# The output projection and the second token layer laid out by tokens, without transposes, the 64-token tail as plain products

### What is the reference?

```python
# attention with a causal window of 64: q, k, v (4, 8, 576, 64) -> x (4, 576, 512)
h = np.maximum(x @ w_in, 0.0)                    # (512 -> 1024)
u, v = (h[..., :512], h[..., 512:])
v_n = (v - mean(v)) / np.sqrt(var(v) + 1e-06)
v_s = np.einsum('ts,bsd->btd', w_spatial, v_n) + b_spatial[None, :, None]
x = (u * v_s) @ w_out                            # y: (4, 576, 512)

h = np.maximum(x.transpose(0, 2, 1) @ w_tok1, 0.0) @ w_tok2   # 576 -> 256 -> 576 tokens
u = x + h.transpose(0, 2, 1)
h2 = np.maximum(u @ w_ch1, 0.0) @ w_ch2          # 512 -> 1536 -> 512
out = u + h2
```

### What was edited?

`y` is computed with the tokens on the partitions, in five units (four of 128 tokens, one of 64), each 512 columns wide: the gated values are the stationary operand and `w_out` the moving one. Its accumulator is then already in the layout that the first token layer needs, and the transposes `t` are gone. ScalarE copies each unit to rows in `uy` (the tail to `gate`) and splits off the high part. `b` likewise takes five units with `w_tok2` stationary. Now the rows are stored as they stand, and the 32 x 32 turns serve the store for the channel layers.

```diff
 FIRST_PE, LOOP_PE, EPILOGUE_PE (the loop):
-        "g00 S0 S1 + g10 + S2 S3 g20 + g30 + g01 + g11 + g21 + g31 + y00 S4 V0 V1 + y10 + y20 + y30 + y01 S5 V2 "
-        "t0 S6 + y11 + y21 + y31 + S7 t1 V3 t2 t3 t4 S8 V4 a0 a1 a2 v0 a3 a4 V5 V6 + v1 + b00 b10 b20 b30 b01 V7 "
-        "V8 b11 b21 b31 v2 + v3 + v4 + u00 + u10 + u20 + u30 + u01 + u11 + u21 + u31 +").split()
+        "g00 S0 S1 + g10 + S2 S3 g20 + g30 + g01 + g11 + g21 + g31 + y0 S4 V0 V1 + y1 + S5 V2 y2 S6 + y3 + S7 V3 "
+        "y4 + S8 V4 a0 a1 a2 a3 v0 a4 V5 V6 + v1 + b0 b1 V7 V8 b2 b3 b4 v2 + v3 + v4 + u00 + u10 + u20 + u30 + "
+        "u01 + u11 + u21 + u31 +").split()
...
-            def project(b, x, part):
-                m, h = halved(x)
-                acc = take_acc(("y", b, x)) if part == 0 else ps[:, BANK_OF["y", b, x], :]
+            def project(b, t, part):
+                acc = take_acc(("y", b, t)) if part == 0 else ps[:, BANK_OF["y", b, t], :]
                 for i in range(KG)[2 * part:2 * part + 2]:
...
-                    if m == 0:
-                        pe.wait_ge(gate_lo, GATE_LO["gl", b, 10 * i + h])
-                    ins = product(acc[:, 0:HALF], [w_out_s[:, s, i, m * P:(m + 1) * P] for s in range(2)],
-                                  [xhl[:, s, i, both[h]] for s in range(2)], i == 0, i == KG - 1)
+                    if t in (0, 2):
+                        pe.wait_ge(gate_lo, GATE_LO["gl", b, 10 * i + (t > 0)])
+                    ins = product(acc[0:rows(t), :], [xhl[:, s, i, toks(t)] for s in range(2)], [w_out_s[:, s, i, :] for s in range(2)], i == 0, i == KG - 1)
...
-            def y_transposes(b, t):
-                acc = take_acc(("t", b, t))
-                for m in range(KD):
-                    if t in (0, 2):
-                        pe.wait_ge(*unit_free(("y", b, 10 * m + (t > 0))))
-                    ins = pe.transpose(acc[0:rows(t), m * P:(m + 1) * P], uy3[:, m, toks(t)], ident[:, :])
-                ins.then_inc(acc_full, 1)
...
-            def second_token_layer(b, x):
-                m, h = halved(x)
-                acc = take_acc(("b", b, x))
+            def second_token_layer(b, t):
+                acc = take_acc(("b", b, t))[0:rows(t), :]
                 for c in range(KT):
...
-                    ins = product(acc[:, 0:HALF], [t1o[:, s, c, m * P:(m + 1) * P] for s in range(2)],
-                                  [tok2_s[:, s, c, both[h]] for s in range(2)], c == 0, c == KT - 1)
+                    ins = product(acc, [tok2_s[:, s, c, toks(t)] for s in range(2)], [t1o[:, s, c, :] for s in range(2)], c == 0, c == KT - 1)
...
             def relu_u(b, x):
                 m, h = halved(x)
                 if b > 0:
-                    act.wait_ge(u2_stored[m], 16 * b)
-                    act.wait_ge(u2_turned, KD * (b - 1) + m + 1)
+                    for t in u_tiles(x):
+                        act.wait_ge(rows_stored[t], 16 * b)
+                        apart(act)
+                        act.wait_ge(u2_turned, U2_TURNED["ut", b - 1, t])
+                        apart(act)
...
+            def y_out(b, t):
+                act.wait_ge(gate_f, max(GATE["sm", b, 10 * m + h] for m in range(KD) for h in range(2) if t in u_tiles(10 * m + h) + [NT - 1]))
+                if t == NT - 1:
+                    apart(act)
+                    act.wait_ge(gate_lo, max(GATE_LO["gl", b, 10 * m + 1] for m in range(KD)))
+                act.wait_ge(*unit_full(("y", b, t)))
+                act.activation(y_rows[t], ps[0:rows(t), BANK_OF["y", b, t], :], ACT.Copy)
+
+            def y_high(b, t):
+                act.wait_ge(*unit_full(("y", b, t)))
+                act.activation(vn[0:rows(t), 0, t, :], ps[0:rows(t), BANK_OF["y", b, t], :], ACT.Copy).then_inc(yt_hi, 1)
...
+            def residual(b, t):
+                dve.wait_ge(*unit_full(("b", b, t)))
+                dve.tensor_tensor(y_rows[t], ps[0:rows(t), BANK_OF["b", b, t], :], y_rows[t], ALU.add).then_inc(acc_dve, 1)
+
+            def turn_residual(b, t):
+                dve.wait_ge(*unit_free(("b", b, t)))
+                if t < NT - 1:
+                    apart(dve)
+                    dve.wait_ge(*unit_full(("b", b, NT - 1)))
+                dve.transpose(turn_at[t], y_rows[t]).then_inc(u2_turned, 1)
...
-                if kind == "sr":
-                    sp.wait_ge(u2_turned, KD * b + x + 1)
-                    for i in range(4):
-                        sp.dma_start(rows_dram[b * S:(b + 1) * S, x * P + 32 * i:x * P + 32 * i + 32].rearrange("(j p) n -> p j n", p=32),
-                                     turn_at[x][32 * i:32 * i + 32, :].rearrange("p (j n) -> p j n", n=32)).then_inc(rows_stored[x], 16)
+                if kind == "st":
+                    sp.wait_ge(u2_turned, U2_TURNED["ut", b, x])
+                    for i in range(rows(x) // 32):
+                        at = b * S + x * P + 32 * i
+                        sp.dma_start(u2_dram[:, at:at + 32].rearrange("(j c) n -> c j n", c=32),
+                                     turn_at[x][32 * i:32 * i + 32, :].rearrange("c (j n) -> c j n", n=32)).then_inc(u2_stored[x], 16)
```

More of the change, by code:

```diff
@@ L74, in bass_attention_gmlp_mixer_kernel @@
     FIRST_ACT = (
-        "gh00 e0 gh10 e1 e2 gh20 gh30 e3 gh01 gh11 yy00 yy10 yy20 o0 gh21 gh31 yy30 e4 th0 o1 yy01 th1 e5 yy11 "
-        "yy21 yy31 e6 th2 o2 o3 th3 o4 e7 th4 e8 ah0 ah1 o5 o6 vr0 vr1 o7 vh0 o8 vr2 vh1 vr3 vt4 vh2 vr4 vh3 uu00 "
-        "uu10 uu20 vh4 uu30 uu01 uu11 uu21 uu31").split()
+        "gh00 e0 gh10 e1 e2 gh20 gh30 e3 gh01 gh11 o0 gh21 gh31 e4 yc0 th0 e5 o1 yc1 th1 yc2 th2 e6 o2 yc3 th3 "
+        "yc4 o3 th4 e7 o4 e8 ah0 ah1 o5 o6 vr0 vr1 o7 vh0 o8 vr2 vh1 vr3 vt4 vh2 vr4 vh3 uu00 uu10 uu20 vh4 uu30 "
+        "uu01 uu11 uu21 uu31").split()
     LOOP_ACT = (
-        "e0 e1 gh00 gh10 e2 gh20 gh30 gh01 gh11 e3 e4 yy00 yy10 yy20 gh21 gh31 o0 yy30 e5 yy01 o1 yy11 th0 yy21 "
-        "e6 yy31 th1 o2 th2 th3 e7 th4 o3 e8 o4 ah0 o5 o6 ah1 vr0 vr1 o7 vh0 o8 vr2 vh1 vt4 vh2 vr3 uu00 vr4 uu10 "
-        "vh3 uu20 uu30 vh4 uu01 uu11 uu21 uu31").split()
+        "e0 e1 gh00 gh10 e2 gh20 gh30 gh01 gh11 e3 e4 gh21 yc0 th0 gh31 o0 o1 yc1 th1 e5 o2 yc2 th2 e6 yc3 th3 "
+        "o3 e7 yc4 th4 o4 e8 ah0 o5 o6 ah1 vr0 vr1 o7 vh0 o8 vr2 vh1 vt4 vh2 vr3 uu00 vr4 uu10 vh3 uu20 uu30 vh4 "
+        "uu01 uu11 uu21 uu31").split()
     EPILOGUE_ACT = (
-        "gh00 gh10 gh20 gh30 ae0 gh01 xe0 gh11 yy00 xe1 yy10 yy20 gh21 gh31 xe2 yy30 xe3 yy01 th0 th1 xe4 yy11 "
-        "yy21 xe5 yy31 we0 th2 th3 th4 ae1 xe6 ah0 ah1 pc0 he0 pc1 pc2 he1 he2 he3").split()
+        "gh00 gh10 gh20 gh30 ae0 gh01 xe0 gh11 xe1 gh21 gh31 xe2 yc0 th0 xe3 yc1 th1 xe4 yc2 th2 xe5 yc3 th3 we0 "
+        "yc4 th4 ae1 xe6 ah0 ah1 pc0 he0 pc1 pc2 he1 he2 he3").split()
     PROLOGUE_DVE = (
@@ L89, in bass_attention_gmlp_mixer_kernel @@
     FIRST_DVE = (
[4 rows of a table removed]
-        "vl2 va4 vn3 vs4 kt0 vn4 vl3 ut3 kt1 vl4").split()
[4 rows of a table added]
+        "vn3 vs4 kt0 vn4 vl3 ut3 ut4 kt1 vl4").split()
     LOOP_DVE = (
         "qt0 qt1 qt2 m0 qt3 m1 qt4 r0 m2 r1 pt0 sa00 sm00 sa10 qt5 gl00 sm10 pt1 sa20 gl10 sa30 sm20 sm30 gl20 "
[3 rows of a table removed]
-        "vl4").split()
[2 rows of a table added]
+        "vo4 vs1 te2 te3 vl0 te4 ut0 ut1 vs2 vn1 vn2 ut2 vl1 kt0 vl2 va4 vs3 kt1 vn3 vs4 ut3 ut4 vn4 vl3 vl4").split()
     EPILOGUE_DVE = (
         "sa00 sm00 gl00 sa10 sm10 gl10 sa20 sm20 sa30 gl20 as0 sm30 xs0 gl30 sa01 sa11 sm01 gl01 sm11 sa21 gl11 "
-        "sa31 xs1 sm21 sm31 xs2 gl21 gl31 as1 xs3 tl0 tl1 tl2 tl3 tl4 al0 al1 te00 cs0 te10 te20 te30 te01 cs1 "
-        "dh0 te11 dh1 dh2 cs2 te21 te31 dh3 ut0 ut1 ut2 ut3").split()
+        "sa31 xs1 sm21 sm31 xs2 gl21 gl31 as1 tl0 xs3 tl1 tl2 tl3 tl4 al0 al1 cs0 te0 te1 dh0 te2 cs1 dh1 "
+        "te3 dh2 cs2 te4 dh3 ut0 ut1 ut2 ut3 ut4").split()
     PROLOGUE_POOL = (
@@ L141, in order_of @@
         return todo
-    WHOLE = ("v", "u", "g", "y", "b")
+    WHOLE = ("v", "u", "g", "y")
     AHEAD = ("kt",)
-    BACK = ("g", "y", "t", "a", "b", "sa", "sm", "gh", "gl", "yy", "th", "tl", "ah", "al", "te", "ut")
+    BACK = ("g", "y", "a", "b", "sa", "sm", "gh", "gl", "yc", "th", "tl", "ah", "al", "te", "ut")
     PE_ORDER, ACT_ORDER, DVE_ORDER, POOL_ORDER = (order_of(e) for e in ("PE", "ACT", "DVE", "POOL"))
@@ L161, in bass_attention_gmlp_mixer_kernel @@
     for kind, b, x, part in PE_ORDER:
-        if kind in ("v", "u", "g", "y", "t", "b", "w") and part == 0 or (kind, x) == ("a", 0):
+        if kind in ("v", "u", "g", "y", "b", "w") and part == 0 or (kind, x) == ("a", 0):
             for c in range(KT if kind == "a" else 1):
@@ L174, in bass_attention_gmlp_mixer_kernel @@
             ENDS += [("acc_a", b, c) for c in range(KT)]
-        if kind in ("t", "w") or kind in WHOLE and part == 1 or kind == "b":
+        if kind in ("b", "w") or kind in WHOLE and part == 1:
             ENDS.append((kind, b, x))
@@ L331, in bass_attention_gmlp_mixer_kernel @@
         tp = ps[:, 6:8, :]
```

(125 more changed lines are left out.)

17 lines of the change are left out of this document (7 added, 10 removed), and 26 rows, old and new, of tables (ALL_SP, FIRST_DVE, LOOP_DVE).

### What did one profiled run look like?

How to read it: one execution, slowest core, us unless ns; L and a number is a source line. 1 busy time by engine, 2 the same in 40 slices (tenths; PEclk the granted TensorE clock), 3 DMA queues, 4 the chain that set the end, 5 groups by cost and what they waited for, 6 DMA issues and landing times.

```text
span 643.9 us, 11558 instructions
## 1 busy us (share of the span) xinstructions
PE 635.5 (99%) x3915; PEld 589.4 (92%) x3915; DVE 438.3 (68%) x1079; ACT 300.8 (47%) x738; POOL 140.9 (22%) x238
## 2 busy tenths in 40 slices
PE   7999999999999999999999999999999999999997
PEld 7899999999999999989999989988889988998886
DVE  5887988687776777766473656776756775755534
ACT  6866466343573334743356234453344453333421
POOL 4551337521324321353009500000000000000000
PEclk9999999999999999999999999999999999999999
DMA  8848244486434872346520364242443422522412
GB/s 219 233 76 175 67 137 130 107 184 129 113 110 122 178 135 84 110 131 172 137 77 1 111 147 153 94 137 65 135 162 97 157 74 66 164 66 66 164 34 98
DMA packets 190873, 77.49 MB, mean 120 GB/s; under 512 B 127328, under 2 KB 177056, under 8 KB 190816
## 3 DMA queue, kind: packets, MB, share of 16 engines
q1 hardware_dynamic: 190816, 76.76, 44.8%
HBM read 55.49 MB, written 21.23 MB: 119 GB/s over the span
## 4 chain that ended last, share of the span: by engine, by line
PE 93%; SPq 2%; DMA 2%; DVE 1%; ACT 0%; issue 0%; POOL 0%; DVEq 0%; POOLq 0%
PE ps L1344 68%; PE ps L1455 13%; PE ps L1424 5%; PE ps L1394 4%; SPq L515 2%; PE ps L1524 1%; DMA early<-in_moe_w_spatial_dram 1%; DMA att<-in_q_dram 0%; PE ps L1350 0%; PE ps L1404 0%; PE ps L1470 0%; PE ps L1469 0%; PE ps L1443 0%; DMA out_dram<-front 0%; DVE front L1243 0%
## 5 line engine op out<-in xcount | busy, mean ns | idle before, releaser
L1344 PE MATMUL ps<-arena 128*128 128x512 f32 (+2 forms) x2052 | 386.3, 341 | 0.0
L1344 PEld LDWEIGHTS ps<-arena 128*128 128x128 f32 x2052 | 328.9, 188 | 29.3
L1344 PE MATMUL ps<-att_r,arena 128*128 128x384 f32 x504 | 101.5, 336 | 0.0
L1344 PEld LDWEIGHTS ps<-att_r,arena 128*128 128x128 f32 x504 | 90.1, 188 | 7.0
L1455 PE MATMUL ps<-arena 128*128 128x288 f32 (+1 forms) x560 | 89.4, 316 | 0.0
L1455 PEld LDWEIGHTS ps<-arena 128*128 128x128 f32 x560 | 80.4, 188 | 4.0
L707 POOL TENSOR_SCALAR att<-att,rinv 128x128 f32<-128x128 f32 x144 | 53.2, 388 | 108.9 <-DVE rinv L1045 108.8
L806 ACT ACTIVATE att<-att,nmax 128x128 f32<-128x128 f32 x144 | 55.9, 391 | 28.5 <-DVE nmax L1034 28.2
L917 ACT ACTIVATE xT<-ps 128x384 f32<-128x384 f32 x54 | 26.5, 491 | 56.0 <-PE ps L1344 56.0
L1219 DVE TENSOR_TENSOR arena<-front,arena 128x1792 fp32r<-128x1792 f32 x16 | 32.4, 2024 | 19.6 <-ACT arena L909 19.5
L1034 DVE CUSTOM_DVE_ANT_0 att<-ps,mask 128x128 f32<-128x128 f32 x144 | 33.1, 285 | 11.8 <-PE ps L1394 10.2
(11 more groups left out here) (115 smaller groups left out, 679.9 us busy)
## 6 DMA issues: line engine op xcount, KB each, us to landing
front<-in_moe_w_ch_dram SPq DMA_DIRECT2D x18, 512.0 KB, 4.6
prob_blocks<-att SPq DMA_DIRECT2D x27, 256.0 KB, 2.3
att<-prob_blocks SPq DMA_DIRECT2D x108, 64.0 KB, 2.0
u_scratch<-uy SPq DMA_DIRECT2D x16, 288.0 KB, 3.4
front<-in_moe_w_ch_dram SPq DMA_DIRECT2D x18, 256.0 KB, 2.7
front<-in_moe_w_ch_dram SPq DMA_DIRECT2D x36, 128.0 KB, 3.3
early<-u_rows SPq DMA_DIRECT2D x18, 256.0 KB, 5.2
att<-in_v_dram SPq DMA_DIRECT2D x16, 256.0 KB, 3.3
```

The lines of the kernel that those rows point to most:

```text
L1344: ins = pe.matmul(dst, w[a], x[c], start=first and n == 0, stop=last and n == 2, skip_group_check=True)
```

### How long did it take before?

| what | value |
|---|---|
| time, median of 3 runs | 646.09 us (645.59 to 646.39) |
| the profiled execution: its time, its span | 646.47 us, 643.9 us |
| PE busy | 635.5 us, 99% |
| DVE, ACT, POOL busy | 68%, 47%, 22% |
| chain that ended last: PE's share | 93% |
| waits of PE that the trace lists, all together | 4.9 us |
| granted TensorE clock | 9 in all 40 slices |
| L1470, 512 columns on 64 stationary columns, mean | 396 ns |
| L1469, 512 columns on 128 stationary columns, mean | 390 ns |

### What happened to the run time?

The kernel now needs 0.66% more time.

The changed kernel takes 650.29 us (median of 4 runs, 649.71 to 650.88) where the kernel before takes 646.05 us in the same job: ratio 1.0066, 95% interval 1.0049 to 1.0083. It is slower by 4.2 us; 644.9 us had been forecast. The profiled spans are 649.0 and 643.9 us, the granted clock is 0.999 and 1.0.

The account below looks back on a forecast made before the run. TensorE was taken to bound the kernel: 85.1 us of products and transposes removed, 83.9 us of wider products added, so 1.2 us less, 646.1 to 644.9 us; 8 in 10 between 643.7 and 646.8.

Parts of the forecast that it names:

- TensorE's chain as gapless: Whole kernel: TensorE's column is full in nearly every slice, and in the last batch products run without a gap.
- off the path, if no new wait arises: ScalarE loses eight 288-column copies per batch and gains five of 512, VectorE's turns grow by a tail tile; no cost.
- y's third tile: In y: needs the gates' second half after 24 products, about 5.6 us, where the first half used to give 6.4 us.
- the relu copies of the channel layers: Copies that might wait for turned tiles and their stores; with the gates' wait, about 0.7 us a batch of TensorE stall.
- The fallback: Strongest way to the other side: gates' wait or relu copies stall TensorE about 0.7 us a batch, 647.7 us; slower: 0.14.
- The sum of products: TensorE, four batches: 85.1 us of products and transposes removed, 83.9 us of 512-column products added, net 1.2 us less.
- The single prices: TensorE, start to start: 288-column product 0.1325 us, transpose 0.11 us, 512-column product 0.233 us.
- The tail in 12 plain products: The 72 products on 64 stationary columns are priced like the rest; the table shows 396 and 390 ns for the widths.

### Why was the prediction wrong?

**The main cause.** The changed kernel is slower by 4.2 us because TensorE now waits inside the attention of the next batch, whose steps (scores S, value products V, numbered by block) are laid between the products of y and of the token layers. TensorE's own work fell by 2.8 us, and its gaps grew by 7.9 us, both read from the timelines; 0.8 us of the difference came back outside the profiled span, for a reason that no run shows. In the loop 6.4 us of products used to lie between the value product V1 and the scores S5; the change left 4.2 us. The probabilities come back by way of DRAM, and ScalarE frees the accumulator bank, at their own pace, so the value product V2 came to wait 1.5 and 1.8 us in the two loop batches, V8 1.1 us in each, and V2 and V3 in the first round 1.5 us together. One gap is of another kind: in the first round the first token layer's last unit lost 1.6 us, because VectorE splits off the low part of y's tail late in its list. Two runs show it from both sides. Three moves in TensorE's list of the changed kernel, with the lists of the other engines left alone, brought 650.3 us down to 646.25 us, with that one gap still there. And in the kernel before, whose products stayed as they were, moving S5 and V2 ahead of 18 products of 288 columns cost 3.0 us (646.04 to 649.08 us), with V2 waiting for the transfer in one batch and for ScalarE's copy in the other.

**The step that failed.** The prediction took TensorE's chain as gapless and then put the other engines "off the path, if no new wait arises", and looked for such a wait only at y's third tile, which needs the gates' second half, and at the relu copies of the channel layers, which need turned and stored tiles. Neither occurred in the changed kernel; there is no wait for gates or for turned tiles among TensorE's waits. What the shorter stretches of products do to the units of attention between them, and whether VectorE has y's tail ready, was not asked: that term was put at nothing, and it measured 7.9 us. The fallback, "stalls TensorE by about 0.7 us a batch, which gives 647.7 us", named the wrong wait and was too small: 2.3 to 2.95 us were added in each of the first three batches.

**The sum of products.** Its direction was right and its size too small: 1.2 us less had been worked out, and the timelines show 2.8 us less. For y's side (96 products of 288 columns and 20 transposes out, 60 products of 512 in) the sum gives 0.94 us less per batch; with the gaps taken out, y and the first token layer together fell by 1.14 us in batch 2 of the loop and by 1.31 us in the last batch. The second token layer grew by 0.48 us in each of these two, where the sum gives 0.63. The single prices were close. A transpose, priced at 0.11 us, took that in the loop, where leaving out 15 in a batch saved 1.65 us in the stretch of y; in the last batch 0.097 us. A product of 512 columns, priced at 0.233 us from a stretch of 16, took 0.2277 us in the 60 of the last batch without a break, and 0.235 us on average in y's shorter stretches in the loop. What the sum left out is the neighbours: a unit of attention of eight records takes 0.81 us ahead of a product and 0.89 us ahead of a transpose, and the 28 products of the first token layer in the last batch, which did not change, took 6.35 us instead of 6.58 once no transposes stood between them. The Trainium skill ("TensorE: Matmul & The Clock Gate", Back-to-back issue gap) puts an isolated 512-column product at full clock at about 216 ns and a stream at about 131 ns; none of the stretches here is below 226 ns a product, so its first figure is the nearer.

**The tail in 12 plain products.** That a product on 64 stationary columns costs like one on 128 held: leaving out four of twelve in the last batch, which has no attention, saved 0.89 us, 0.222 us each. Over the whole kernel 16 fewer products saved 3.7 us between the two profiled runs, as that price says, but 2.1 us between the medians; the rest is open.

**The new waits on the other engines.** Moving two ScalarE copies (of the first attention outputs, o0 and o1) ahead of an exponential won 1.2 us, and moving one VectorE copy ahead of a residual addition won 1.2 us, where the gaps that these copies had been blamed for came to 3.3 and 2.2 us. A value product needs a free bank and arrived probabilities; the trace names the last of the two, and with it gone the other showed, 1.0 us of it in batch 2 of the loop. The Trainium skill says ("TensorE: Matmul & The Clock Gate", Architectural detail) that ScalarE and VectorE take their queues strictly in order; this trace agrees, as the copies o0 and o1, whose input was there at 171.7 us, ran at 176.95 us, behind an exponential that had to wait for its maximum until 173.77 us, with ScalarE idle until then, and behind the new copies of y.

**What could be had.** With the three moves in TensorE's list, the two ScalarE copies and the VectorE copy moved, and the low part of y's tail split off earlier in the first round, the layout without transposes takes 645.16 us, 0.9985 of the kernel before (0.9976 to 0.9994), and with two further moves in TensorE's list 644.75 us (0.9973 to 0.9996), not clear of each other. Of these 0.9 and 1.3 us only 0.1 and 0.5 us are in the profiled span (643.3 and 642.9 us, 643.4 before); the rest is the smaller time outside it. The sum with all gaps closed had said 642.3 us. What keeps the rest is open: with the same lists the probabilities for one value product arrived at least 0.8 us later in one batch than in the other, and a single profile cannot show how often.

### What carries over to other kernels?

Where one chain of work fills an engine and another one with a long round trip is laid between its pieces, the pieces are also the cover of the round trip; a change that shortens or regroups them has to be laid out anew in that engine's list, or its gain can come back as waits. Price for each interleaved step the time between its producer and its consumer, before and after, and not the busy time alone. And when a wait is to be removed, ask what else the waiting instruction needs: the profile names only what came last.

### What did the hardware show beyond that?

In the first round of the changed kernel a VectorE addition on 128x4 values took 1.25 us, where the same instruction takes 0.16 us elsewhere, and a cast of 64x256 took 1.27 us where it took 0.29 us in the kernel before, both while GpSimd ran its tensor additions of L751. VectorE's and GpSimd's timeline of the kernel after:

```profile
94.09 1.27 DVE L1101 CAST arena<-early 64x256 fp32r<-64x256 f32 x1
95.28 1.25 DVE L1063 TENSOR_SCALAR den<-psums 128x4 f32<-128x4 f32 x1
...
93.89 3.30 POOL L751 TENSOR_TENSOR arena<-early,arena 128x512 fp32r<-128x512 f32 x3
```

The Trainium skill ("SBUF — State Buffer", SBUF: two separate sides) says that the two engines share a pair of ports, and that GpSimd, or VectorE with two SBUF inputs or in a mode that uses both ports, holds it for a whole instruction. These rows would fit that, but the trace does not give VectorE's mode, and no run here took GpSimd's work away, so it is not shown. About 2 us of VectorE's time went there, ahead of the turn of the probabilities (pt4), and the chain that ended last runs from these rows through pt4 and the transfer to V3. So the 1.1 us that V3 lost in the first round are not shown to come from the shorter products alone.
